# GpSimd's order in a gated linear-attention and two-MLP kernel: decayed operands and key scalings placed earlier

**Profile.** The page is one execution under the profiler, slowest core; times in us unless marked ns, Lnnn a source line. Parts: engine busy times, 40 slices in busy tenths (PEclk is TensorE's granted clock), DMA queues, the critical chain, the costliest instruction groups (busy, mean ns, idle before and its releaser), DMA issues.

```text
span 976.0 us, 23912 instructions
## 1 busy us (share of the span) xinstructions
PE 954.7 (98%) x9426; PEld 794.2 (81%) x9426; DVE 666.1 (68%) x1074; ACT 404.6 (41%) x853; POOL 549.7 (56%) x441
## 2 busy tenths in 40 slices
PE   7989999999999999999999999999999999999998
PEld 5979987888888888888887888787888778888887
DVE  4886657566857767684525967788677889577670
ACT  4543334334324433333343545444633436444423
POOL 7598886555666665565232415778526688211134
PEclk6899999999999999999999999999999999999999
DMA  8554433434454442434141536443064441254201
GB/s 301 170 171 126 150 132 117 159 133 167 156 173 136 149 152 101 162 136 141 57 183 20 214 99 230 162 150 119 34 226 153 150 152 64 91 189 162 82 1 65
DMA packets 51359, 135.12 MB, mean 138 GB/s; under 512 B 7408, under 2 KB 10928, under 8 KB 51248
## 3 DMA queue, kind: packets, MB, share of 16 engines
q1 hardware_dynamic: 51248, 133.58, 39.7%
HBM read 107.30 MB, written 25.17 MB: 136 GB/s over the span
## 4 chain that ended last, share of the span: by engine, by line
PE 84%; POOL 8%; issue 5%; DVE 2%; ACT 1%; DMA 0%; SPq 0%; POOLq 0%; DVEq 0%; ACTq 0%
PE ps_down L948 7%; PE ps_down L949 7%; PE ps_down L950 7%; PE ps_val L948 6%; PE ps_val L949 6%; PE ps_val L950 6%; PE ps_gate L948 6%; PE ps_gate L950 6%; PE ps_gate L949 6%; PE ps_level L1057 4%; PE ps_level L1262 3%; PE ps_level L1264 3%; PE ps_level L1263 3%; PE ps_val L1262 1%; PE ps_val L1264 1%
## 5 line engine op out<-in xcount | busy, mean ns | idle before, releaser
L2063 POOL TENSOR_TENSOR h_lo<-h_raw,h_hi 128x512 fp32r<-128x512 f32 (+1 forms) x84 | 111.7, 1330 | 214.6 <-ACT h_hi L1374 205.7
L948 PE MATMUL ps_down<-h_hi,down_hi 128*128 128x512 f32 (+1 forms) x360 | 135.3, 376 | 0.8 <-POOL h_lo L2063 0.8
L949 PE MATMUL ps_down<-h_hi,down_lo 128*128 128x512 f32 (+1 forms) x360 | 132.6, 368 | 0.0
L950 PE MATMUL ps_down<-h_lo,down_hi 128*128 128x512 f32 (+1 forms) x360 | 132.4, 368 | 0.0
L1662 DVE TENSOR_TENSOR h_raw<-h_raw,ps_val 128x512 f32<-128x512 f32 (+1 forms) x84 | 51.0, 608 | 90.0 <-PE ps_val L950 87.2
L1374 ACT ACTIVATE h_hi<-h_raw 128x512 fp32r<-128x512 f32 (+1 forms) x84 | 48.0, 571 | 140.7 <-DVE h_raw L1662 140.7
L948 PE MATMUL ps_gate<-x_hi,up_weights 128*128 128x512 f32 (+1 forms) x252 | 94.0, 373 | 0.0
L948 PE MATMUL ps_val<-x_hi,up_weights 128*128 128x512 f32 (+1 forms) x249 | 90.8, 365 | 1.7 <-ACT y_last L1420 1.7
L950 PE MATMUL ps_gate<-x_lo,up_weights 128*128 128x512 f32 (+1 forms) x252 | 91.2, 362 | 0.0
L949 PE MATMUL ps_gate<-x_hi,up_weights 128*128 128x512 f32 (+1 forms) x252 | 91.0, 361 | 0.0
L949 PE MATMUL ps_val<-x_hi,up_weights 128*128 128x512 f32 (+1 forms) x249 | 90.0, 362 | 0.0
(11 more groups left out here) (296 smaller groups left out, 2378.6 us busy)
## 6 DMA issues: line engine op xcount, KB each, us to landing
ring<-sums_dram SPq DMA_DIRECT2D x72, 640.0 KB, 4.8
r_block<-in_r_blk_dram SPq DMA_DIRECT2D x22, 768.0 KB, 4.6
chunk_in<-in_a_t_dram SPq DMA_DIRECT2D x24, 512.0 KB, 3.5
chunk_in<-in_a_n_dram SPq DMA_DIRECT2D x22, 384.0 KB, 4.3
sums_dram<-sum_lo SPq DMA_DIRECT2D x24, 320.0 KB, 3.0
staging<-in_weights_dram SPq DMA_DIRECT2D x18, 384.0 KB, 3.8
raw<-in_blocks_dram SPq DMA_DIRECT2D x8, 576.0 KB, 5.9
sums_dram<-sum_hi SPq DMA_DIRECT2D x12, 320.0 KB, 2.6
```

Source lines behind the costliest of these rows:

```text
L948: nc.tensor.matmul(dst, w_hi, x_h, start=first, stop=False)
L949: nc.tensor.matmul(dst, w_lo, x_h, start=False, stop=False)
L950: return nc.tensor.matmul(dst, w_hi, x_l, start=False, stop=last)
L2063: nc.gpsimd.tensor_tensor(h_lo[:, f % 3, 0:WIDTH[t]], h_raw[:, f % 2, 0:WIDTH[t]], h_hi[:, f % 3, 0:WIDTH[t]].bitcast(F32), ALU.subtract). ...
```

**Old kernel.**

| what | value |
|---|---|
| median of 3 runs | 977.74 us |
| profiled execution, its own time | 977.77 us |
| its span | 976.0 us |
| TensorE busy | 954.7 us (98%) |
| VectorE busy | 666.1 us (68%) |
| ScalarE busy | 404.6 us (41%) |
| GpSimd busy | 549.7 us (56%) |

**Reference program.**

```python
for t in range(S):                       # B=4, H=8, S=768, D=48
    cur = einsum('bhd,bhe->bhde', u * k[t], v[t])
    y[t] = einsum('bhd,bhde->bhe', r[t], state + cur)
    state = w * state + einsum('bhd,bhe->bhde', k[t], v[t])
x = y.reshape(B * S, H * D)              # 3072 tokens x 384
x = (silu(x @ gate) * (x @ val)) @ out   # d_ff 1536
x = x / sqrt(mean(x * x) + 1e-6) * rms_g
x = (silu(x @ gate2) * (x @ val2)) @ out2
```

**Change tried.** In the third chunk (g = 2, between slots 3 and 15 of the first tile) `for_sums` moves from slot 6 to slot 4, `for_carried` from slot 8 to 4, and the next chunk's first two `scale_k` from slots 9 and 12 to 5. In all later chunks the second `scale_k` moves from the fraction 0.8 to 0.55, and in one slot the first two `scale_k` stand ahead of `weigh_k`. The third and fourth `scale_k` stay. No operation is added or dropped, and only GpSimd's program changes.

```diff
+def carried_spot(g):
+    return LOW_AT[g] + FOR_SECOND["carried"] if g == BY_LEVELS else spot(g, FOR_CARRIED)
+def sums_spot(g):
+    return LOW_AT[g] + FOR_SECOND["sums"] if g == BY_LEVELS else spot(g, FOR_SUMS)
+def keys_spot(g, l):
+    return LOW_AT[g] + FOR_SECOND["scale"][l] if g == BY_LEVELS and l < FIRST_TWO else spot(g, SCALE_K[l])
...
-FOR_CARRIED, FOR_SUMS, WEIGH, SCALE_K = 0.45, 0.3, (0.6, 0.97), (0.5, 0.8, 0.97, 0.97)
+FOR_CARRIED, FOR_SUMS, WEIGH, SCALE_K = 0.45, 0.3, (0.6, 0.97), (0.5, 0.55, 0.97, 0.97)
+FOR_SECOND = {"sums": 1, "carried": 1, "scale": (2, 2)}
...
-                        if spot(g, FOR_CARRIED) == at:
+                        if sums_spot(g) == at:
+                            for_sums(g)
+                        if carried_spot(g) == at:
                             for_carried(g)
-                        if spot(g, FOR_SUMS) == at:
-                            for_sums(g)
                         if g + 1 < NCH:
+                            for l in range(FIRST_TWO):
+                                if keys_spot(g, l) == at:
+                                    scale_k(g + 1, l)
                             for half in range(2):
                                 if spot(g, WEIGH[half]) == at:
                                     weigh_k(g + 1, half)
-                            for l in range(LEVELS):
-                                if spot(g, SCALE_K[l]) == at:
+                            for l in range(FIRST_TWO, LEVELS):
+                                if keys_spot(g, l) == at:
                                     scale_k(g + 1, l)
```

**After the run.** The kernel needs nearly the same time, 0.31% more.

| what | before | after |
|---|---|---|
| median, 20 runs each | 977.19 us | 981.16 us |
| profiled execution, its own time | 977.77 us | 984.02 us |
| its span | 976.0 us | 982.2 us |
| TensorE busy | 954.7 us | 956.5 us |
| VectorE busy | 666.1 us | 680.0 us |

The ratio after/before is 1.0031, with a 95% interval of 1.0016 to 1.0046: a loss of 0.3%. VectorE is busy for 13.9 us more although its program is unchanged.

A forecast was written before the change was run, and what follows sets the result against it. TensorE, busy for 98% of the span, was taken as the bound. Gains of 1.29, 0.85 and 0.78 us sum to 2.9 us, with VectorE's pause and the clock cancelling; forecast 974.8 us, range 970.8 to 978.4.

The forecast's parts named there:

- the later chunks' new order gives nothing: Later chunks, from 140 us on: TensorE hardly waits there, so their new order was given no gain.
- GpSimd's order can only matter where TensorE stands idle for it: Whole kernel: TensorE is busy for 98% of the span, so only the first tile's idle time was counted.
- the 2.9 us gained from three pauses: First tile: TensorE's pauses on GpSimd, 1.29 us at 52.45, 0.85 at 60.27 and 0.78 at 72.33, would go.
- a growth of VectorE's pause would cancel against a better clock: First tile: VectorE's 1.14 us pause at 70.59 may grow; less clock fall in 71 to 76 us, up to 1.7 us.
- The way named for a slower end: First tile: delayed split holds up ScalarE and TensorE, longer pause with low clock; 2 to 3 us more, 980.5 us.
- the delayed `h_lo` at 43 us: First tile: the split of hidden values starts some 3 us later than 40.00 us, still ahead of its use.

**Why the prediction was wrong.**

The prediction was 974.8 us, within 0.5% most likely; the measured median is 981.16 us, 0.3% above before and outside the range of 970.8 to 978.4.

**The main cause: GpSimd's weighed keys fell onto VectorE's split of the next tile's x.** The change puts the first two key scalings ahead of the first weighing. In the two chunk windows that end the first and second tile (g = 4 and g = 8), the weighing slides from just before VectorE's three `x_lo` operations to beside them. `x_lo` and the GpSimd operation don't run side by side: at the second tile change `x_lo` of 128x512 took 0.98, 0.92 and 1.22 us before, and 2.27, 1.21 and 2.30 after, and TensorE, which begins the new tile with `x_lo`, paused for 0.20 and 1.29 us there and 1.00 at the first. At the later tile changes the new order is harmless: at the third a split took 2.33 us beside a weighing, but the splits were over 3.5 us ahead of the tile start, and TensorE didn't wait. The kernel before with the new order in these two windows alone took 982.91 us (ratio 1.006, 1.0042 to 1.0078); the whole change with the old order in these two windows took 975.91 us (0.9986, 0.9974 to 0.9999); and with the new place of the second scaling kept but the weighing put first again, 977.44 us (0.9996).

**The step that failed: "the later chunks' new order gives nothing", because TensorE hardly waits from 140 us on.** The prediction put this term at nothing and said that GpSimd's order can only matter where TensorE stands idle for it. That TensorE doesn't wait before the change says that nothing can be gained, not that nothing can be lost. The new order alone, third chunk untouched, took 984.5 us, 1.006 of before. The slack of `x_lo` was small: at the second tile change the splits took 3.16 us and ended 0.40 us ahead of the matmul that came nearest to waiting, and with 5.63 us TensorE paused for 1.5.

**The second error: that the 2.9 us gained from three pauses would last to the end.** It was said that the pauses of 1.29, 0.85 and 0.78 us, all ending on GpSimd, would go, and that a growth of VectorE's pause would cancel against a better clock. With the third chunk's move alone, the kernel took 976.77 us against 977.75, ratio 0.9993 (0.998 to 1.0007): a gain of 1.0 us at the median, which its interval doesn't tell from none. In its trace all three pauses are gone. Four pauses of 0.31 to 0.58 us on VectorE, on ScalarE and on nothing that the profile shows ("issue") have come, VectorE's own is 1.30 for 1.14, and the granted clock between 60 and 80 us is 1.00 for 0.91. Its lead on the kernel before, read from the starts of ScalarE's same operations, grew from 0.3 us at 39 us to 2.6 at 79, near what was forecast. Then the same move put a weighing of 1.86 us beside the first split at the first tile change (1.99 us for 0.67). From the last matmul of the old tile's output product to the first behind the new tile's nine gate matmuls TensorE took 2.39 us for 1.20, and 1.2 us of lead were left at 91 us. The prediction had no term for this. The size of the early gain is an indication only: from 39 us to the first tile change it was 2.3 us here, 2.9 with the old order in the two windows and 0.8 with the whole change, and executions of kernels that are unchanged up to there were up to 1.4 us slower or 1.5 us faster than before over that stretch.

**The way named for a slower end was not the one that came.** It was that the delayed `h_lo` at 43 us would hold up ScalarE and TensorE. The delay was forecast well (the split began at 42.77 us), and it made no long pause (0.39 us on VectorE at 44.86 us is the nearest): with the third chunk's move alone no time was lost.

**What stays open.** In the profiled execution with the new order in the two windows alone, the span is 4.8 us longer; the two tile starts, measured in the same way, account for 4.4 us of it (3.31 for 1.20 us and 4.50 for 2.19). Between them it has pauses of 0.85 us at 105 us (0.25 before) and 0.56 at 120, both ending on "issue", and a better clock behind them (1.00 for 0.93 from 134 to 160 us); with the scatter of single executions the rest can't be split further. The whole change (1.0031) loses less than the later chunks' part alone (1.006). The third chunk's move, about 1 us better by itself, can give part of that; in the traces it also makes the meeting at the first tile change cheaper (2.59 us for that start, against 3.41 with the later chunks' part alone). But nine of the 20 executions of the whole change took 975.7 to 978.6 us, where most executions of before lie too, while all twelve with the new order in the later chunks alone or in the two windows alone took 980.37 us or more. Only one execution of the whole change, of 984.02 us, was traced, so what the short ones do otherwise isn't known. With the first weighing in the two windows cut to an eighth of its columns, the kernel took 980.25 us, 0.27% above before; the second weighing, left whole, still met a split (2.34 us), which cost 0.9 us at the tile start, and the rest isn't explained. And what feeds the "issue" pauses of up to 1.95 us within the bursts of short matmuls wasn't tried.

**What to carry to other kernels.**

When one engine's operations are reordered, look beyond the consumers of what moves: list the two-input VectorE operations that run beside the new places, above all where a tile or phase starts with their result. A long GpSimd operation belongs behind a short critical VectorE chain or well ahead of it, never where its run covers the chain's start, and where two long operations meet the chain, shortening one leaves the other's price. An idle-free consumer in the trace before means no gain to be had there; how little slack its producers have must be read separately. Where the chain ended 3.5 us ahead of its use, the same meeting cost nothing; where it ended 0.40 us ahead, it cost 2.3 us. And a move that makes one stretch faster shifts what meets at the next tile start, so its gain must be followed past it.

**What the runs showed of the hardware.**

VectorE's `tensor_tensor` with both inputs in SBUF didn't run slower beside a GpSimd `tensor_tensor`: it stood until that ended, and then took a fixed time. Over the traces, each `x_lo` of 128x512 that started inside a GpSimd operation ended 0.54 to 0.58 us after that operation's end, whatever its length: beside the weighing of 138.64 to 140.49 us it ended at 141.04, beside the key scaling of 137.46 to 138.53 at 139.09, beside the shortened weighing of 137.35 to 137.75 at 138.30. With 128x256 it was 0.28 us. With no GpSimd operation beside it, the 128x512 one took 0.69 us. So the price of a meeting is set by what is left of the GpSimd operation: 1.6 us beside most of a weighing (2.27 to 2.34 us for 0.69), 0.1 to 0.7 us beside the shorter operations (0.81 to 1.37). The other way round, a weighing that started at 141.58 while an `x_lo` ran until 142.17 took 2.26 us for 1.85.

The Trainium skill's page "SBUF — State Buffer", section "🔬 SBUF: two separate sides", states that the port pair of the two engines "is an exclusive lock, not a bandwidth split", held for the whole instruction by whichever starts first, and taken by a VectorE operation with two SBUF inputs against a GpSimd operation that reads SBUF. This case's traces agree, with the 0.55 us above; had that rule been laid beside the three `x_lo` and the moved weighing, a wait like the 1.29 us at 144.54 us could have been looked for ahead.

The recorded duration of such an operation includes its wait for the other engine, so a blocked VectorE shows as busier, not as idle. Of VectorE's 13.9 us more busy time for the same program, 7.4 us are in the `x_lo` operations, each taken by its recorded duration. How much of such waiting costs time depends on the slack: with the old order put back in the two windows VectorE was busy for 678.5 us, 12.4 more than before, and the kernel lost nothing (0.9986).
